# Where GpSimd's decay of the keys to the block's end stands in the attention rounds

## The chip, the cores and the metric

The kernel runs on one core of a Trainium2 chip. The metric is the device time of the program in microseconds (us). Five engines work side by side, each in the order of its own instructions, and meet at semaphores: TensorE (PE; its weight loads are PEld), VectorE (DVE), ScalarE (ACT), GpSimd (POOL) and SyncE (SP, which here only issues transfers).

## The reference, cut to what matters

Three stages follow each other. The first is a linear recurrence per batch and head, with 4 x 8 of them, 768 steps and a head of 48:

```
mag = sqrt(a_re^2 + a_im^2);  scale = min(mag, 0.999) / (mag + 1e-6)
S   = (a * scale)[t] * S + outer(k[t], v[t])      # complex state, 48 x 48
y[t] = q[t] @ Re(S)
```

Its rows, 3072 tokens of 384 values, go through a mixture of 8 experts (each token to one expert, 384 tokens an expert, `relu(x @ w1) @ w2`), and that through `(x @ w_a * x @ w_b) @ w_out`. The change is in the first stage alone; one operation of it, the low part of `w_out`, belongs to the third.

## The kernel before, in words

The recurrence is computed in chunks of 128 steps. There are 24 chunks `g` (4 batches, 6 chunks each), with all 8 heads side by side in the 384 columns. Decays are products of magnitudes, so the kernel sums their logarithms with a matmul and takes the exponential; the rotations are cosines and sines of summed phases.

`pipeline` (L308) runs each engine over the chunks. After `start` there is a loop of 11 iterations `it`, each with two rounds: `body` with `u = 0` (the first round) and `body` with `u = 1` (the second). Two last bodies without preparation follow. A round works at three depths at once: `late` is chunk g (its output), `mid` is chunk g+1 (its scores and its state), `pre` is chunk g+2 (its decays, rotated queries and keys). Beside them a fourth kind of work, `prep`, makes logarithms, angles and phases for pairs of chunks, `m = it+1` to `it+4`, 128x768 at a time. The order within a round is written out by hand for each engine.

GpSimd's round, before: for each half of the heads, `decay_qk` (L442) multiplies queries and keys by their decays and `rotate` (L449, L450) by cosine and sine; then for each half `decay_to_end` (L475) multiplies the rotated keys by `to_end`, the decay to the end of the block of 64, into `kxt`. In the second round `split_wo_low` (L482) then makes the low part of one tile of the output weights. All of these read and write SBUF.

What touches these:

- ScalarE's `decays` (L530) makes `dec` (L533, L534) and `to_end` (L539) for `pre`. There is one buffer `to_end`: L539 of a chunk waits for `kxt_made` of the chunk before. In the first round `decays` stands behind `copy_turned` (L527, L528), `cosines` (L608), `arctan` (L613) and a table load (L630). In the second round it stands behind `copy_turned` only, and ahead of the squares (L582, L588) and the second `copy_turned`.
- TensorE's round: `turn` (L738, into `ps_t`), the logits (L863), `sum_mids` and `sum_ends` (L746, L750; the first waits for `log_made`), the near products (L797, L808, L819), `turn` of the other half, L829, `sum_phase` (L771 to L773, which waits for `ends_made`, that is for L539), the output (L841, L847), products and span sums (L797, L758, L808), the state (`add_to_state`, L782, which waits for `kxt_made` of `mid`), the turned output (L857) and L819, L829.
- VectorE's round: in the second one it begins with `log_twice_capped` (L1034, "the doubled log", `twice_made`). Then come `scale` (L965, L978; reads PSUM), the second step of the state (L996, L1000), `square_sum` (L1015), `scale` of the other half and `reduce_phase` (L1062, L1066). It ends with `left_side` (L1048), `invert` (L1026, L1028), `ratio` (L1072), `log_decay` (L1042, "the log", `log_made`) and `mask` (L1009). The first round has `angle` (L1056), the state steps, `denominator` (L1021) and the first step of `mid` (L986, L990) ahead of its `mask`.
- SyncE waits for `wo_low` at the end of an iteration and then issues the next tile of output weights and four loads of `a`.

After the last body GpSimd makes the constants of the routing; a barrier at the block's end separates the attention from the experts.

Of the kernel before, what the change touches and what calls it, by code (L numbers as in the profile page):

```python
# [71 lines left out]
def ev(g, per, k, back=0):  # L72


    return g * per + ((2 - back) * per + k)
# [52 lines left out]
def attention(nc, ctx, t, q, k, v, a_re, a_im, w_gate, w_out, x_dram, logits):  # L128
# [39 lines left out]
    def first_constants(pool):  # L168
        step(pool, nc.gpsimd.memset(half_pi[:], PI / 2))
        step(pool, nc.gpsimd.memset(eps[:], 1e-6))  # L170
        step(pool, nc.gpsimd.memset(ident[:], 0.0))
        select(pool, ident[:], [[-1, P]], 0, 1, fill=1.0, op=ALU.not_equal)
        step(pool, nc.gpsimd.memset(tri_turns[:], 2 / PI))
        select(pool, tri_turns[:], [[1, P]], 0, -1)
        step(pool, nc.gpsimd.memset(tri_half[:], 0.5))
        select(pool, tri_half[:], [[1, P]], 0, -1)
        step(pool, nc.gpsimd.memset(last_row[:], 1.0))
        select(pool, last_row[:], [[0, P]], -(P - 1), 1)
        pool.sem_inc(const_made, 1)
# [3 lines left out]
    def sum_constants(pool):  # L183
        blocks = lambda x: x[:].rearrange("p (b i) -> p b i", i=W0)

        step(pool, nc.gpsimd.memset(tri_pos[:], 1.0))
        select(pool, blocks(tri_pos), [[-W0, NB], [0, W0]], -half, 1)
        select(pool, blocks(tri_pos), [[W0, NB], [1, W0]], 0, -1)
        step(pool, nc.gpsimd.memset(tri_neg[:], -1.0))
        select(pool, blocks(tri_neg), [[W0, NB], [0, W0]], half - 1, -1)  # L190
        select(pool, blocks(tri_neg), [[-W0, NB], [-1, W0]], -1, 1)
        step(pool, nc.gpsimd.tensor_tensor(to_mid[:], tri_pos[:], tri_neg[:], ALU.add))

        step(pool, nc.gpsimd.memset(mid_to_end[:], 1.0))
        select(pool, blocks(mid_to_end), [[-W0, NB], [0, W0]], -half, 1)
        select(pool, mid_to_end[:].rearrange("p (h i) -> p h i", i=C), [[C, P // C], [0, C]], C - 1, -1)
        step(pool, nc.gpsimd.memset(end_bias[:], 0.0))
        step(pool, nc.gpsimd.memset(end_bias[C:P, :].rearrange("p (b c) -> p b c", b=B)[:, :, NCH - 1:NCH], -1e4))
        pool.sem_inc(const_made, 1)
# [24 lines left out]
    with ExitStack() as inner:  # L224
# [52 lines left out]
        s = {n: inner.enter_context(nc.semaphore("r_" + n)) for n in per}  # L277
# [3 lines left out]
        r_pass = inner.enter_context(nc.semaphore("r_pass"))  # L281
# [10 lines left out]
        def after(name, g, k=1, back=0):  # L292

            return ev(g, per[name], k, back)

        def credit(eng, *made):
            for n in made:
                eng.sem_inc(s[n], (1 if n in ("logits_summed", "logits_copied") else 2) * per[n])

        def after_loads(g, u, n):  # L300

            return g * (8 * n) + (16 - 8 * u) * n
# [22 lines left out]
        with nc.Block(no_gpsimd_drain=True) as block:  # L325
# [93 lines left out]
            def of_tile(x, tile):  # L419
                return x[:, tile, :] if isinstance(tile, int) else \  # L420
                    x[:, bass.ds(tile, 1), :].rearrange("p o n -> p (o n)")

            def twice(x):
                x = x.rearrange("p (h d) -> p h d", d=D)
                return x.unsqueeze(2).broadcast_to([P, x.shape[1], 2, D])

            def halves(x):
                rows = x[:, :, 0:D]
                part, head, last = (list(n) for n in rows.ap)
                return bass.AP(rows.tensor, rows.offset, [part, head, [IM, 2], last])  # L430

            @block.gpsimd
            def _(pool):
                credit(pool, "qk_decayed", "rotated", "kxt_made", "wo_low")

                def decay_qk(g, u, hf):
                    if hf == 0:
                        pool.wait_ge(s["decays_made"], after("decays_made", g))
                        pool.wait_ge(qk_loaded[u], after_loads(g, u, 2))
                        pool.sem_inc(r_pass, 1)  # L440
                    cs = slice(HH * D * hf, HH * D * hf + HH * D)
                    nc.gpsimd.tensor_tensor(qk_dec[:, :, cs], qk[:, u, :, cs], dec[:, :, cs], ALU.mult  # L442
                                            ).then_inc(s["qk_decayed"], 1)

                def turn_by(u, hf):
                    hs = slice(HH * hf, HH * hf + HH)
                    cs = slice(HH * D * hf, HH * D * hf + HH * D)
                    by = cos_sin[:, u, :, cs].rearrange("p i (h d) -> p h i d", h=HH)
                    nc.gpsimd.tensor_tensor(halves(rot[:, 0, hs, :]), twice(qk_dec[:, 0, cs]), by, ALU.mult)  # L449
                    nc.gpsimd.tensor_tensor(halves(rot[:, 1, hs, :]), twice(qk_dec[:, 1, cs]), by, ALU.mult  # L450
                                            ).then_inc(s["rotated"], 1)

                def rotate(g, u, m, hf):
                    pool.wait_ge(s["qk_decayed"], after("qk_decayed", g, hf + 1))
                    if hf == 0:
                        pool.wait_ge(s["sines_made"], after("sines_made", m))
                    pool.wait_ge(s["turned"], after("turned", g, hf + 1, back=1))
                    pool.sem_inc(r_pass, 1)
                    turn_by(u, hf)

                def rotate_first(hf):
                    pool.wait_ge(s["qk_decayed"], after("qk_decayed", 0, hf + 1))
                    if hf == 0:
                        pool.wait_ge(first_sines, 1)
                    turn_by(0, hf)

                def decay_to_end(g, u, hf):
                    hs = slice(HH * hf, HH * hf + HH)
                    cs = slice(HH * D * hf, HH * D * hf + HH * D)
                    pool.wait_ge(s["rotated"], after("rotated", g, hf + 1))  # L470
                    if hf == 0:
                        pool.wait_ge(s["ends_made"], after("ends_made", g))
                        pool.wait_ge(s["added"], after("added", g, 1, back=2))
                    pool.sem_inc(r_pass, 1)
                    nc.gpsimd.tensor_tensor(halves(kxt[:, u, hs, :]), halves(rot[:, 1, hs, :]),  # L475
                                            twice(to_end[:, cs]), ALU.mult).then_inc(s["kxt_made"], 1)

                def split_wo_low(tile):
                    pool.wait_ge(s["wo_high"], after("wo_high", tile, 1))
                    pool.sem_inc(r_pass, 1)  # L480
                    high, low = (of_tile(w, tile) for w in wo)
                    nc.gpsimd.tensor_tensor(low, wo_raw[:], high.bitcast(F32), ALU.subtract).then_inc(s["wo_low"], 1)  # L482

                def keys_and_queries(g, u, m):
                    for hf in range(2):
                        decay_qk(g, u, hf)
                        rotate(g, u, m, hf)
                    for hf in range(2):
                        decay_to_end(g, u, hf)

                def start():
                    sum_constants(pool)
                    other_constants(pool)
                    pool.wait_ge(zeroed, 1)
                    for hf in range(2):
                        decay_qk(0, 0, hf)
                    for hf in range(2):
                        rotate_first(hf)
                    for hf in range(2):
                        decay_to_end(0, 0, hf)  # L500
                    keys_and_queries(1, 1, 0)

                def body(late, mid, pre, prep):
                    u, m1, m2, m3, m4, parity, other, it = prep or (None,) * 7 + (G // 2 - 1,)
                    if pre:
                        keys_and_queries(*pre, m1)
                    if late and late[1] == 1:
                        split_wo_low(it)

                first_constants(pool)  # L510
                pipeline(pool, start, body)
                constants_of_route(pool, step, t)

# [1483 lines left out]
```

## Time and profile before

| what | value |
|---|---|
| median of 3 runs | 1156.14 us (1156.01 to 1156.51) |
| profiled execution, its own time | 1154.99 us |
| its span | 1153.0 us |
| mean granted TensorE clock in it | 0.974 |
| PE busy in the span | 1066.3 us (92%) |
| DVE busy | 835.8 us (72%) |
| ACT busy | 517.5 us (45%) |
| POOL busy | 476.1 us (41%) |

The attention takes the first 413 us of the span, the experts the rest. The shares are means over both. A timeline row reads: start, duration, engine, line, operation, output <- inputs, shapes, number of instructions merged, and in brackets the idle time before it with what ended it. Starts of neighbouring instructions of one engine overlap a little, so the step from one start to the next is the time that one costs.

### The profile page before, as it was taken

Reading aid. Unit: us, or ns where it says so; the run is one execution under the profiler, and the core shown is the slowest. Engines: PE = TensorE matmul, PEld = TensorE weight load, DVE = VectorE, ACT = ScalarE, POOL = GpSimd, SP = SyncE. Lnnn points to the kernel's source line nnn. Section 1 sums busy time; section 2 is a strip of 40 time slices with the busy share of each in tenths; the row PEclk is TensorE's granted clock in tenths of the full one; section 3 lists DMA queues with packets and bytes.
Section 4 is the critical chain, followed back from the end, with each engine's and each line's share of the span. In section 5 each row is a group of like instructions: output and inputs, shape, how many; then the busy total and the mean of one; then the engine's idle time right before and its main releaser. Section 6 shows DMA issues by size and latency. Waiting matters only on the chain.

```text
span 1153.0 us, 36491 instructions
## 1 busy us (share of the span) xinstructions
PE 1066.3 (92%) x14125; PEld 979.4 (85%) x14125; DVE 835.8 (72%) x1792; ACT 517.5 (45%) x963; POOL 476.1 (41%) x468
## 2 busy tenths in 40 slices
PE   1799999999999934999999999999999999999997
PEld 1588777787777733999999999999999999999997
DVE  5899999999999957784774774774774774874221
ACT  6767777776777541313423423323323323323422
POOL 6576666666766433812402502502502502502401
PEclk9999999999999965999999999999999999999999
DMA  6244333444433352122021021021021021030000
GB/s 130 58 85 88 81 74 84 89 89 89 87 82 74 86 179 94 47 75 75 7 84 60 7 90 53 7 98 46 8 103 39 14 104 32 14 112 24 15 7 21
DMA packets 171922, 75.20 MB, mean 65 GB/s; under 512 B 148336, under 2 KB 166512, under 8 KB 171888
## 3 DMA queue, kind: packets, MB, share of 16 engines
q1 hardware_dynamic: 168816, 65.30, 21.7%
q0 software_dynamic: 3072, 9.44, 2.5%
q8 instruction: 22, 0.36, 0.1%
q14 instruction: 12, 0.10, 0.0%
HBM read 65.29 MB, written 9.44 MB: 65 GB/s over the span
## 4 chain that ended last, share of the span: by engine, by line
PE 58%; DVE 4%; issue 1%; DMA 1%; ACT 0%; POOL 0%; SPq 0%; DVEq 0%; POOLq 0%; ACTq 0%
PE tb L1932 26%; PE acc L1578 7%; PE acc L1580 7%; PE acc L1579 7%; PE tb L1578 2%; PE tb L1579 2%; PE tb L1580 2%; DVE slot L1292 1%; PE ps_r L1491 1%; DMA w1s<-in_moe_w 1%; PE tb L1885 0%; PE tb L1561 0%; PE tb L1886 0%; PE tb L1889 0%; DVE thr L1284 0%
## 5 line engine op out<-in xcount | busy, mean ns | idle before, releaser
L1758 ACT CAST ab_high<-ab 128x384 fp32r<-128x384 f32 x96 | 49.2, 513 | 223.9 <-DVE ab L1841 208.1
L1626 POOL TENSOR_TENSOR w_low<-w1s,w_high 128x384 fp32r<-128x384 f32 x64 | 65.7, 1035 | 144.0 <-ACT w_high L1703 144.0
L1841 DVE TENSOR_TENSOR ab<-tb,a_sb 128x384 f32<-128x384 f32 x96 | 53.4, 556 | 98.9 <-PE tb L1932 93.6
L1551 POOL DMA_INDIRECT xg<-x_rows,tok_next x24 | 25.8, 1075 | 219.9 <-issue 190.1
L1932 PE MATMUL tb<-x_high,wb_high 128*128 128x384 f32 x288 | 99.7, 346 | 0.0
L1844 DVE TENSOR_TENSOR ab_low<-ab,ab_high 128x384 fp32r<-128x384 f32 x96 | 54.1, 564 | 60.0 <-ACT ab_high L1758 60.0
L1932 PE MATMUL tb<-x_high,wa_high 128*128 128x384 f32 x288 | 97.5, 338 | 0.0
L1578 PE MATMUL acc<-wo_high,ab_high 128*128 128x384 f32 x288 | 97.0, 337 | 0.4 <-DVE ab_low L1844 0.4
L1932 PE MATMUL tb<-x_high,wa_low 128*128 128x384 f32 x288 | 96.9, 337 | 0.0
L1580 PE MATMUL acc<-wo_high,ab_low 128*128 128x384 f32 x288 | 96.5, 335 | 0.0
L1932 PE MATMUL tb<-x_high,wb_low 128*128 128x384 f32 x288 | 96.5, 335 | 0.0
L1579 PE MATMUL acc<-wo_low,ab_high 128*128 128x384 f32 x288 | 96.5, 335 | 0.0
L1754 ACT COPY a_sb<-tb 128x384 f32<-128x384 f32 x96 | 46.1, 480 | 110.4 <-PE tb L1932 104.6
L442 POOL TENSOR_TENSOR qk_dec<-qk,dec 128x384 f32<-128x384 f32 x48 | 50.8, 1060 | 102.2 <-ACT dec L534 101.8
L978 DVE TENSOR_TENSOR x<-ps_t,span_dec 112x512 f32<-112x512 f32 x144 | 89.9, 678 | 0.0
L1632 POOL TENSOR_TENSOR w_low<-w2s,w_high 128x384 fp32r<-128x384 f32 x64 | 71.5, 1117 | 41.4 <-ACT w_high L1714 41.2
L1292 DVE TENSOR_TENSOR slot<-best,thr 128x768 bf16<-128x768 f32 x80 | 86.8, 1104 | 0.9
L1774 DVE SCALAR_TENSOR_TENSOR hid_low<-tb,hid_high 128x384 fp32r<-128x384 f32 x64 | 35.5, 554 | 60.7 <-ACT hid_high L1740 59.9
L475 POOL TENSOR_TENSOR kxt<-rot,to_end 128x384 f32<-128x384 f32 x48 | 71.2, 1502 | 0.0
L1578 PE MATMUL acc<-hid_high,w_high 128*128 128x384 f32 x192 | 67.2, 350 | 0.6 <-DVE hid_low L1774 0.6
L1932 PE MATMUL tb<-x_low,wa_high 128*128 128x384 f32 x288 | 65.5, 335 | 0.0
L1932 PE MATMUL tb<-x_low,wb_high 128*128 128x384 f32 x288 | 65.5, 335 | 0.0
(314 smaller groups left out, 3068.3 us busy)
## 6 DMA issues: line engine op xcount, KB each, us to landing
w1s<-in_moe_w SPq DMA_DIRECT2D x8, 1536.0 KB, 6.4
w2s<-in_moe_w SPq DMA_DIRECT2D x8, 1152.0 KB, 9.5
a_re_in<-in_a_re SPq DMA_DIRECT2D x32, 192.0 KB, 2.9
a_im_in<-in_a_im SPq DMA_DIRECT2D x32, 192.0 KB, 3.7
qk<-in_q SPq DMA_DIRECT2D x26, 192.0 KB, 2.7
qk<-in_k SPq DMA_DIRECT2D x26, 192.0 KB, 3.3
vv<-in_v SPq DMA_DIRECT2D x48, 96.0 KB, 2.9
x_rows<-ysb SPq DMA_DIRECT2D x24, 192.0 KB
```

What stands on the lines that cost most here:

```text
L442: nc.gpsimd.tensor_tensor(qk_dec[:, :, cs], qk[:, u, :, cs], dec[:, :, cs], ALU.mult).then_inc(s["qk_decayed"], 1)
L475: nc.gpsimd.tensor_tensor(halves(kxt[:, u, hs, :]), halves(rot[:, 1, hs, :]), twice(to_end[:, cs]), ALU.mult).then_inc(s["kxt_made"], 1)
L978: nc.vector.tensor_tensor(view(xw[n][:, hs, :]), mixed, by, ALU.mult).then_inc(s[f"scaled{w}"], 1)
L1292: ins = v.tensor_tensor(above[:, gs, :], scores, thresholds_of, ALU.is_ge)
L1578: nc.tensor.matmul(out_ap, left[0], right[0], start=start, stop=False)
L1579: nc.tensor.matmul(out_ap, left[0], right[1], start=False, stop=False)
L1580: return nc.tensor.matmul(out_ap, left[1], right[0], start=False, stop=stop)
L1626: nc.gpsimd.tensor_tensor(w1p[1][:, f % NW1, :, :], w1_tile(f), w1p[0][:, f % NW1, :, :].bitcast(F32), ALU.subtract).then_inc(s["w1_low"], 1)
L1632: nc.gpsimd.tensor_tensor(w2p[1][:, f % 2, :], w2s[:, f, :], w2p[0][:, f % 2, :].bitcast(F32), ALU.subtract).then_inc(s["w2_low"], 1)
L1841: nc.vector.tensor_tensor(ab[:, f % 2, :], tb[(2 * f + 1) % 4][:, 0:CAP], a_sb[:, f % 2, :], ALU.mult).then_inc(s["ab_made"], 1)
L1844: nc.vector.tensor_tensor(abp[1][:, f % 2, :], ab[:, f % 2, :], abp[0][:, f % 2, :].bitcast(F32), ALU.subtract).then_inc(s["ab_low"], 1)
L1932: mm = nc.tensor.matmul(tb[(2 * f + m) % 4][:, 0:CAP], w[:, k, :], x[:, k, :], start=(n == 0), stop=(n == len(terms) - 1))
```

## The change

GpSimd's `keys_and_queries` is split in two. Between the rotation and `decay_to_end` GpSimd now waits: in the first round for `twice_made` of pair `m3`, in the second for `log_made` of pair `m2`. In the second round `split_wo_low` still follows `decay_to_end`, so it comes behind the wait too. A pass over `r_pass` (a semaphore count, no work) comes along with each wait. `start` and the two last bodies keep the order without waits.

```diff
-                def keys_and_queries(g, u, m):
+                def queries_and_keys(g, u, m):
                     for hf in range(2):
                         decay_qk(g, u, hf)
                         rotate(g, u, m, hf)
+
+                def keys_to_end(g, u):
                     for hf in range(2):
                         decay_to_end(g, u, hf)
...
-                    keys_and_queries(1, 1, 0)
+                    queries_and_keys(1, 1, 0)
+                    keys_to_end(1, 1)
...
                     if pre:
-                        keys_and_queries(*pre, m1)
+                        queries_and_keys(*pre, m1)
+                    if u == 0:
+                        pool.wait_ge(s["twice_made"], after("twice_made", m3))
+                    if u == 1:
+                        pool.wait_ge(s["log_made"], after("log_made", m2))
+                    if pre:
+                        pool.sem_inc(r_pass, 1)
+                        keys_to_end(*pre)
                     if late and late[1] == 1:
                         split_wo_low(it)
```

## Rows read from the trace of the kernel before

**Rows 1.** Windows: busy us (and instructions) of each engine, granted clock, DMA share, GB/s.
```profile
180.00:210.00 30.00, 29.02 (x804) 23.89 (x802) 28.81 (x40) 22.23 (x40) 20.63 (x17) 1.00 0.38 82
```

**Rows 2.** Waits, 45 to 395 us: us in total, times, longest us.
```profile
PE ps_e L746 <- DVE log_r L1042: 7.4, 10, 0.8
```

**Rows 3.** Timeline of VectorE, end of a second round.
```profile
202.85 1.13 DVE L1048 TENSOR_SCALAR left<-a_re_in 128x768 bf16 x1
203.91 1.76 DVE L1026 TENSOR_TENSOR den<-den,den_inv 128x768 f32<-128x768 f32 x1
...
207.47 1.55 DVE L1072 TENSOR_TENSOR arc<-a_im_in,den_inv 128x768 f32<-128x768 f32 x1
208.95 0.94 DVE L1042 SCALAR_TENSOR_TENSOR log_r<-log_twice,log_mag_eps 128x768 f32<-128x768 f32 x1
```

**Rows 4.** Timeline of GpSimd, the same stretch.
```profile
202.56 1.01 POOL L450 TENSOR_TENSOR rot<-qk_dec,cos_sin 128x384 f32<-128x384 f32 x1
203.53 3.00 POOL L475 TENSOR_TENSOR kxt<-rot,to_end 128x384 f32<-128x384 f32 x2
206.50 1.71 POOL L482 TENSOR_TENSOR wo_low<-wo_raw,wo_high 128x384 f32 x1
```

**Rows 5.** Timeline of VectorE while GpSimd is idle.
```profile
52.90 0.95 DVE L1026 TENSOR_TENSOR den<-den,den_inv 128x768 f32<-128x768 f32 x1
...
54.88 0.96 DVE L1072 TENSOR_TENSOR arc<-a_im_in,den_inv 128x768 f32<-128x768 f32 x1
55.75 0.55 DVE L1048 TENSOR_SCALAR left<-a_re_in 128x768 bf16<-128x768 f32 x1
```

**Rows 6.** Timeline of TensorE, from the turn to the phase sum, four rounds.
```profile
85.95 1.08 PE L738 MATMUL ps_t<-ident,rot 128*112 128x128 f32 x8 [0.31 <-issue]
...
92.58 0.91 PE L771 MATMUL ps_e<-theta,tri_turns 128*128 128x384 f32 x2
...
116.16 1.08 PE L738 MATMUL ps_t<-ident,rot 128*112 128x128 f32 x8 [0.24 <-issue]
...
192.67 1.09 PE L738 MATMUL ps_t<-ident,rot 128*112 128x128 f32 x8
...
198.53 0.91 PE L771 MATMUL ps_e<-theta,tri_turns 128*128 128x384 f32 x2
...
207.54 1.08 PE L738 MATMUL ps_t<-ident,rot 128*112 128x128 f32 x8 [0.24 <-issue]
...
214.42 0.91 PE L771 MATMUL ps_e<-theta,tri_turns 128*128 128x384 f32 x2
```

**Rows 7.** Timeline of ScalarE, last instruction of `decays` in two first rounds.
```profile
91.85 0.59 ACT L539 ACTIVATE to_end<-ps_e,end_bias 128x384 f32<-128x384 f32 x1
...
182.99 0.58 ACT L539 ACTIVATE to_end<-ps_e,end_bias 128x384 f32<-128x384 f32 x1
```

**Rows 8.** Timeline around the second round's start: VectorE, GpSimd, TensorE.
```profile
193.57 0.94 DVE L1034 SCALAR_TENSOR_TENSOR log_twice<-log_mag 128x768 f32 x1
...
196.32 1.01 POOL L442 TENSOR_TENSOR qk_dec<-qk,dec 128x384 f32<-128x384 f32 x1 [3.10 <-ACT dec L534]
...
196.88 0.87 DVE L996 SCALAR_TENSOR_TENSOR decayed<-state,going_on,span_dec 112x384 f32<-112x384 f32 x1
...
204.72 0.69 PE L758 MATMUL ps_e<-spans,log_r 128*64 128x66 f32 x16
```

**Rows 9.** Timeline of GpSimd in the start: two pairs of keys.
```profile
39.65 1.99 POOL L475 TENSOR_TENSOR kxt<-rot,to_end 128x384 f32<-128x384 f32 x2
...
48.76 3.41 POOL L475 TENSOR_TENSOR kxt<-rot,to_end 128x384 f32<-128x384 f32 x2
```

**Rows 10.** Timeline of TensorE after the loop.
```profile
395.05 0.69 PE L797 MATMUL ps_s<-qd,kd 112*64 112x64 f32 x16 [1.44 <-DVE scores L1009]
...
397.33 1.91 PE L738 MATMUL ps_t<-ident,rot 128*112 128x128 f32 x8 [0.21 <-DVE x L978]
```

**Rows 11.** Timeline of TensorE, one first round of the loop.
```profile
270.96 1.50 PE L746 MATMUL ps_e<-log_r,to_mid 128*128 128x384 f32 x2 [0.77 <-DVE log_r L1042]
```

## The prediction

> **What bounds the kernel now.** I read the page's slices first, then the windows of the attention, the waits there, and the timelines of one iteration engine by engine. The attention's loop has two nearly full engines: in 30 us VectorE is busy for 28.81 and TensorE for 29.02 [rows 1]. Which one decides is told by the waits: VectorE waits for nobody to speak of, while TensorE waits ten times, 7.4 us in total, for the log L1042 [rows 2]. The reader should see that this wait comes once an iteration, at the first round's start, and that it is short: TensorE has only about 0.75 us to win there. The experts behind the attention are bound by TensorE with their own operations and see nothing of the change but an earlier start.
>
> Why is the log late? At the second round's end VectorE does L1048, L1026, L1028, L1072 and L1042 from 202.85 to 209.89 [rows 3], while GpSimd turns and decays keys until 208.21 [rows 4]. The same operations with GpSimd idle take 0.95, 0.96 and 0.55 us instead of 1.76, 1.55 and 1.13 [rows 3, 5]. L1042, which begins when GpSimd has ended, takes 0.94. The two engines hold each other up, and GpSimd pays too: 3.00 us for a pair of keys against 1.99 [rows 4, 9].
>
> **The second round's wait.** GpSimd's last rotation still ends at 203.57 [rows 4], so L1048 is held as before and then takes its free time; everything behind it is free. From about 203.6: L1048 0.5, L1026 and L1028 at steps of 0.98 (from 52.90 over one instruction to 54.88 it is 1.98 for both [rows 5]), L1072 0.87 (to 55.75), L1042 0.94. That ends the log at 203.6 + 0.5 + 1.98 + 0.87 + 0.94 = 207.9 instead of 209.89, 2.0 us earlier if the round reaches this point on time. The next part takes up to 0.6 of it back.
>
> Behind the wait stand two key operations, `split_wo_low` and, after them, the next `decay_qk`. They start near 208.5 and need 3 x 1.0 us, to 211.5. The next `decay_qk` had been waiting for ScalarE's decays until 213.84 (one period of 30.46 behind 183.38, after 5.63 us of idle time), so 2 us of cover remain. L539 of the next first round, which needs these keys, begins at 213.45, again 2 us later. TensorE needs them only in L782, some 10 us later. SyncE's queue is held behind `wo_low`: its loads go out about 3.3 us later, over 4.4 us, and end near 216; its next wait was over at 219 anyway, and these loads are read 10 us after that. I cost all of it at nothing; with the 2 us of cover gone it would be 1 to 1 on the chain.
>
> **The first round's wait.** L1021 and L986 of VectorE are slowed there by keys (1.49 and 1.36 us; free about 1.0 and 0.54), but TensorE's L782 and L829 stand ahead of the next two VectorE instructions, L990 and the mask, and end at 191.79 and 192.74. The mask begins at 192.94 already. So this wait gives VectorE 0.1 us at most: it then waits for TensorE. What does it cost? The keys start behind L1034 [rows 8], at about 194.4 + 0.28 (the delay from L534's end to L442's start in the timeline is 183.10 to 183.38), and take between 1.99 and 3.41 us [rows 9]. I take 1.99, since beside them VectorE now runs only L965 and L978, which read PSUM and last 0.68 us whether GpSimd works or not. So `kxt` is there at 196.7, and L539, which has one buffer, starts at 196.8 instead of 195.95. TensorE needs its result at 198.53 [rows 6]: 1.1 us are left. Queued behind L539 on ScalarE are the squares and the second copy; they move by 0.5 us past their cover, so L1015 comes 0.4 us late. `decay_qk` now starts at 196.7 (before 196.32) and catches L996 from its beginning.
>
> What the row shows: L996 took 0.87 us when it began 0.56 us into L442 [rows 8] and 0.62 in the first round, where GpSimd was idle. The Trainium skill (SBUF — State Buffer, "Who interferes with whom") says that whoever issues first takes the shared ports for the whole instruction and the other fully blocks. By the nearest row the hold is some 0.25 us; by that rule it is up to 0.7 us for L996, and L1015 could be blocked by a rotation as well, 1.0 us more.
>
> I carry both ends, 0.4 to 1.4 us late at L1015. The deadline is TensorE's L758 at 204.72 [rows 8], which needs the phase of L1066; that ended at 202.94. Even 1.4 us late it is 204.34, in time. The log then ends between 208.1 and 208.5. TensorE's logits end at 209.26, so L746 no longer waits: the wait of 0.75 us goes in each case.
>
> **What is late next.** Not VectorE. L771 needs L539 of the first round. From the turn L738 to L771 TensorE alone needs 5.86 us (192.67 to 198.53), but today it takes 6.88 (207.54 to 214.42) [rows 6]. ScalarE starts at the turn too and goes without a gap through L527, L528, L608, L613, the table load, L533, L534 to L539, which ends 5.6 us after L527 began. This chain holds none of the log in it. Its length shows in the first passage: there the log cost only 0.53 us of waiting, L539 ended at 92.44 [rows 7], L771 started 0.14 us behind it, and from the turn it was 6.63 us. In the steady state L539 ends at 183.57 and L771 starts 0.39 later [rows 7]. So the passage falls from 6.88 to 6.63 and no further: 0.25 us an iteration. The first iteration confirms it as a period: from 85.95 to 116.16 is 30.21 us [rows 6], the others have 30.46.
>
> **The sum.** Ten passages from a second to a first round. The first already goes at 6.63: 0. Eight go from 6.88 to 6.63: 2.0 us. One, at 270.96, has a low clock (L746 takes 1.50 for 0.91 [rows 11]) and reaches L771 late by its own work, so ScalarE doesn't bind: it gets back the 0.77, say 0.8 us. After the loop there is no table load and no phase sum. There L797 waited 1.44 us for the mask behind the log [rows 10]. The mask comes 1.4 to 1.8 us earlier, and then ScalarE's copy of the keys, done at 393.82, binds: L797 starts at 393.96, 1.1 us earlier. VectorE's L965 and L978 start at 393.4 instead of 394.81, so the turn L738 follows 1.4 us earlier: 1.4 us. Then the clock: from L738 to L841 TensorE ran at the lower level after 2.0 us of gaps (1.44, 0.39, 0.21), L738 with 1.91 for 1.08 us [rows 6, 10], with L829 and L841 (1.62 for 1.14) about 1.5 us. With gaps of 0.8 us it may keep 2.4 GHz, since nine of ten passages with 0.8 to 1.0 us of gaps kept it. Between 0 and 1.5 I take 0.75, as one passage of such a length did lose it. Together 2.0 + 0.8 + 1.4 + 0.75 = 4.95 us. GpSimd's routing constants follow ScalarE's last copy and so the same chain; the whole gain arrives at the barrier and passes to the experts.
>
> Against the profiled execution, 1154.99 (span 1153.0 and 1.99 around it), that gives 1150.0. The median of the runs is 1.15 above it, so I predict 1151.2.
>
> **The rivals.**
>
> TensorE alone binds (0.08). If ScalarE's chain isn't the limit, passages fall to 5.86 plus the loop's 0.1: 9 x 0.9, 0.7 in the first, and 2.9 behind the loop, 11.7 us, so 1144.5. For it speaks that VectorE would be early enough; against it, the gapless ScalarE queue.
>
> The second round swallows it (0.18). The late squares and held L996, L1015 push L1066 past 204.6, or VectorE meets GpSimd elsewhere, and the passage stays as it is. What remains is the end behind the loop and chance in the clock, 0 to 2.3 us: 1155. That the change doesn't separate the engines at all belongs here; the operations would keep their 1.5 to 1.8 us. Against it: GpSimd can't start keys before the log by construction.
>
> ScalarE's late L539 in the second round decides (0.12), slower. It counts as soon as it ends after 198.39, that is when the pair of keys takes over 3.0 us. With 3.41 [rows 9] L539 ends at 198.8, L771 is 0.4 late, L1066 then ends at 205.0 and L758 is another 0.3 late: 0.7 lost against 0.25 gained, in eleven iterations 5 us, less 1.4 behind the loop: 1159.5. Against it: the 3.41 stood beside two-input VectorE operations, which are absent now.
>
> **How the numbers follow.** The forecast, ScalarE's chain binds, has 0.62. Its own range is 1148.5 (the clock is kept everywhere, 1.6 more at 270) to 1153.5 (one more loss of clock). The range given, 1147.5 to 1155.8, takes in most of the swallowed case too and leaves out the far rivals. What a measurement can tell here is 0.2%, 2.3 us. Faster by more: 0.58 of the forecast, 0.08 of the first rival and 0.02 of the second, 0.68. Within: 0.20. Slower: 0.12.
>
> **What would show it.** L1026, L1028 and L1072 of the second round at 0.95 us and L1048 ended by GpSimd's rotation as before; the wait of L746 for the log gone, and in its place TensorE idle 0.5 to 0.8 us before L771, released by ScalarE's L539; turn to turn 30.21 us; L539 in the second round released by the keys. A turn-to-turn time at 29.5 or an unchanged 30.46 makes the forecast wrong, as does TensorE waiting for L539 in the second round.

## The result and the profile after

The changed kernel takes 1150.66 us (median of 5, 1149.94 to 1151.84), the kernel before 1156.14 (5 runs, 1155.83 to 1156.61): ratio 0.9952, interval 0.9938 to 0.9967, so 5.5 us or 0.48% faster. In a second series of runs it was 1150.59 against 1156.23, 0.9947 (0.9934 to 0.9961). The profiled execution took 1150.92, with a span of 1149.0 us.

In the lines of after, every line of ScalarE, TensorE and VectorE stands ten higher: L738 of before is L748, L539 is L549, L1042 is L1052. The lines of GpSimd that are named keep theirs. In the kernels of the experiments the numbers differ by a few lines again; what is written and read (`to_end<-ps_e`) tells which instruction it is.

First the waits of the changed kernel, 45 to 395 us (us in total, times, longest us):

```profile
POOL kxt L475 <- DVE log_r L1052: 55.4, 11, 5.0
POOL kxt L475 <- DVE log_twice L1044: 54.5, 11, 6.9
...
ACT to_end L549 <- POOL kxt L475: 11.0, 11, 1.0
...
PE ps_e L781 <- ACT to_end L549: 6.5, 10, 0.7
...
DVE mag L1025 <- ACT im L598: 4.8, 11, 0.4
```

The log has vanished from TensorE's waits. In its place stands another one of almost the same size, for ScalarE's L549: 6.5 us where [rows 2] had 7.4. GpSimd's two new waits, 110 us in total, cost nothing by their length. Only what they hold up counts.

The same in order of time, TensorE at one passage from the second to the first round, which answers to [rows 6]:

```profile
178.42 1.08 PE L748 MATMUL ps_t<-ident,rot 128*112 128x128 f32 x8 [0.24 <-issue]
179.34 0.80 PE L873 MATMUL ps_y<-wg,xt 128*128 128x8 f32 x6
179.99 0.89 PE L756 MATMUL ps_e<-log_r,to_mid 128*128 128x384 f32 x2
...
185.04 0.91 PE L781 MATMUL ps_e<-theta,tri_turns 128*128 128x384 f32 x2 [0.64 <-ACT to_end L549]
...
208.62 1.08 PE L748 MATMUL ps_t<-ident,rot 128*112 128x128 f32 x8 [0.24 <-issue]
```

L756 follows the logits at once. From the turn to the phase sum it is 6.62 us (before 6.88), from turn to turn 30.20 (before 30.46).

VectorE at the second round's end, which answers to [rows 3]:

```profile
205.36 0.55 DVE L1058 TENSOR_SCALAR left<-a_re_in 128x768 bf16 x1
205.82 0.95 DVE L1036 TENSOR_TENSOR den<-den,den_inv 128x768 f32<-128x768 f32 x1
206.81 0.96 DVE L1038 SCALAR_TENSOR_TENSOR den_inv<-den,den_inv 128x768 f32<-128x768 f32 x1
207.89 0.96 DVE L1082 TENSOR_TENSOR arc<-a_im_in,den_inv 128x768 f32<-128x768 f32 x1
208.77 0.95 DVE L1052 SCALAR_TENSOR_TENSOR log_r<-log_twice,log_mag_eps 128x768 f32<-128x768 f32 x1
```

4.4 us instead of 7.0: every operation has the duration that it had with GpSimd idle [rows 5]. More than half of the 2.7 us doesn't arrive, though. The turn came at 192.67 before and at 193.75 here, so 1.08 has to be taken off to compare: the log ends at 208.64 on the old scale, 1.25 us earlier than 209.89. The rest was lost at the same round's start: on the old scale these five operations begin 1.4 us later than before, as the next rows explain (VectorE, ScalarE and GpSimd):

```profile
197.96 1.38 DVE L1006 SCALAR_TENSOR_TENSOR decayed<-state,going_on,span_dec 112x384 f32<-112x384 f32 x1
...
200.36 1.63 DVE L1025 SCALAR_TENSOR_TENSOR mag<-mag,im 128x768 f32<-128x768 f32 x1 [0.43 <-ACT im L598]
```

```profile
198.15 0.58 ACT L549 ACTIVATE to_end<-ps_e,end_bias 128x384 f32<-128x384 f32 x1 [1.01 <-POOL kxt L475]
```

```profile
195.99 1.98 POOL L475 TENSOR_TENSOR kxt<-rot,to_end 128x384 f32<-128x384 f32 x2 [4.77 <-DVE log_twice L1044]
197.92 1.01 POOL L442 TENSOR_TENSOR qk_dec<-qk,dec 128x384 f32<-128x384 f32 x1
```

The keys, now behind the doubled log, end at 197.97. GpSimd's next L442 starts just ahead of L1006, which takes 1.38 us instead of 0.87 [rows 8]. L549 waits 1.01 us for the keys, the squares behind it come late, and L1025, which adds them, starts late and takes 1.63 us instead of 0.96.

Where the 4.0 us between the two profiled spans lie, by three marks on TensorE (last turn of a loop iteration, last logits):

| stretch | before | after | difference |
|---|---|---|---|
| to the first turn at a loop's end | 85.95 | 87.77 | +1.82 |
| ten iterations, turn to turn | 305.70 | 302.39 | -3.31 |
| last turn to the start of the last logits | 19.81 | 17.41 | -2.40 |
| the rest, the experts | 741.54 | 741.43 | -0.11 |

### The profile page after: what moved, and what is told of

The parts are those of the page before. It is cut to its first block, busy times and chain, and to the rows that moved or that the text cites. A ratio compares the mean times of both kernels' runs of the same rounds, so it can differ in the third digit from the quotient of the medians.

```text
span 1149.0 us, 36535 instructions
## 1 busy us (share of the span) xinstructions
PE 1064.8 (93%) x14125; PEld 978.2 (85%) x14125; DVE 819.2 (71%) x1792; ACT 517.0 (45%) x963; POOL 442.0 (38%) x468
## 4 chain that ended last, share of the span: by engine, by line
PE 58%; DVE 4%; DMA 1%; issue 1%; ACT 0%; POOL 0%; SPq 0%; DVEq 0%; POOLq 0%; ACTq 0%
PE tb L1942 26%; PE acc L1588 7%; PE acc L1590 7%; PE acc L1589 7%; PE tb L1588 2%; PE tb L1589 2%; PE tb L1590 2%; DVE slot L1302 1%; PE ps_r L1501 1%; DMA w1s<-in_moe_w 1%; PE tb L1571 0%; DVE thr L1294 0%; PE tb L1895 0%; PE tb L1896 0%; PE tb L1899 0%
## 5 line engine op out<-in xcount | busy, mean ns | idle before, releaser
L475 POOL TENSOR_TENSOR kxt<-rot,to_end 128x384 f32<-128x384 f32 x48 | 49.6, 1055 | 109.9 <-DVE log_r L1052 55.4
L442 POOL TENSOR_TENSOR qk_dec<-qk,dec 128x384 f32<-128x384 f32 x48 | 56.3, 1175 | 28.9 <-ACT dec L544 28.6
```

## The experiments

**The second round's wait alone**, and **the first round's alone.** Each leaves out two lines of the change, the first one these:

```diff
-                    if u == 0:
-                        pool.wait_ge(s["twice_made"], after("twice_made", m3))
```

> The second round's wait (for the log) alone. Theory A: the same turn-to-turn time as the full change, 30.2 to 30.3 us, TensorE released at L771 by ScalarE's L539 with 0.65 us of idle time, no wait for the log; in sum 1150.7 us within 1. L1006's counterpart in the second round back at 0.87 us and no wait of L539 for the keys there. Rival B (both waits carry a part): 1152 to 1154 us.

The second one leaves out these:

```diff
-                    if u == 1:
-                        pool.wait_ge(s["log_made"], after("log_made", m2))
```

> The first round's wait (for the doubled log) alone, no wait in the second round. Theory A (the second round's wait brings the log forward; the first round's wait brings nothing, because VectorE then waits for TensorE): L1042's log still comes late, TensorE keeps its wait of about 0.75 us for it once an iteration, turn to turn stays near 30.5 us, in sum 1156 us or up to 2 us more, since the keys now hold L539 and L996 of the second round. Rival B (both waits carry a part of the gain): turn to turn near 30.35 and 1153 to 1154 us.

The second round's wait alone: 1150.41 us, before in the same series 1155.17, ratio 0.9955 (0.9937 to 0.9973). That is the whole change's gain. From turn to turn it took 30.21 us. Its log ended at 207.67, the turn began at 207.42, and TensorE uses the log 1.57 us behind the turn (178.42 to 179.99 in the rows above): 1.3 us to spare, against 0.5 with both waits.

```profile
206.72 0.95 DVE L1050 SCALAR_TENSOR_TENSOR log_r<-log_twice,log_mag_eps 128x768 f32<-128x768 f32 x1
```

In its waits the keys stand behind the log and TensorE behind ScalarE, as in the full change:

```profile
POOL kxt L475 <- DVE log_r L1050: 51.1, 11, 4.6
...
PE ps_e L779 <- ACT to_end L547: 6.5, 10, 0.7
```

The first round's wait alone: 1176.79 us, ratio 1.0182 (1.0156 to 1.0209), 32.54 us from turn to turn. Both theories missed this, mine by 19 us. The wait that I called free costs 2.1 us an iteration where the other doesn't make up for it. In its profile TensorE waits for the log twice as long as before, 0.8 us more:

```profile
185.10 1.08 PE L746 MATMUL ps_t<-ident,rot 128*112 128x128 f32 x8 [0.24 <-issue]
188.40 1.10 PE L754 MATMUL ps_e<-log_r,to_mid 128*128 128x384 f32 x2 [1.58 <-DVE log_r L1050]
217.64 1.08 PE L746 MATMUL ps_t<-ident,rot 128*112 128x128 f32 x8 [0.24 <-issue]
220.95 0.91 PE L754 MATMUL ps_e<-log_r,to_mid 128*128 128x384 f32 x2 [1.60 <-DVE log_r L1050]
```

All of the 2.1 us lies between the first round's turn and the second round's: 17.66 us (185.10 to 202.76), where the kernel before takes 15.58 (177.09 to 192.67). TensorE's clock isn't the reason. It fell in some of these iterations (L754 took 1.10 above), but those whose granted clock was 1.00 take 32.4 to 32.5 us too; those at 0.95 take 32.5 to 32.9.

**Where that loss comes from.** ScalarE's hold at the one buffer `to_end` was taken away by a second one, in the kernel with the first round's wait alone.

```diff
-        to_end = sbi("to_end", [P, HD])
+        to_end = sbi("to_end", [P, 2, HD])
...
-                    act.wait_ge(s["kxt_made"], after("kxt_made", g, 2, back=1))
+                    act.wait_ge(s["kxt_made"], after("kxt_made", g, 2, back=2))
```

> The first round's wait alone, which took 32.5 us from turn to turn, with two buffers for the decay to the end, so that ScalarE doesn't wait for the keys. Theory G (the loss comes through ScalarE: L539's hold delays the squares and L1015): the wait of 1.0 us at L539 goes, VectorE's wait for the square of 0.43 us goes, turn to turn falls by 0.3 to 0.6 us, and by more if that chain is all of it. Theory H (the loss comes from VectorE and GpSimd meeting at other instructions: L996 held by the later decay_qk, and more two-input instructions held in the first round): 32.0 to 32.5 us stay, some 1172 us or more.

1172.23 us, ratio 1.015 (1.0127 to 1.0173). The third to tenth iterations take 32.2 to 32.6 us: some 0.2 us fell, 1.8 or more stay. Theory H holds. The wait at L539 is gone and L1015 free again (0.96 us), but VectorE's instructions that GpSimd holds are now others. (L994, L998 and L1004 here are L986, L990 and L996 of before.) Its timeline, in the first round:

```profile
189.13 1.35 DVE L994 TENSOR_TENSOR decayed<-state,span_dec 112x384 f32<-112x384 f32 x1
190.61 0.56 DVE L998 TENSOR_TENSOR state<-decayed,ps_u 112x384 f32<-112x384 f32 x1
191.31 1.50 DVE L1004 SCALAR_TENSOR_TENSOR decayed<-state,going_on,span_dec 112x384 f32<-112x384 f32 x1
```

and in the second:

```profile
204.03 1.39 DVE L1004 SCALAR_TENSOR_TENSOR decayed<-state,going_on,span_dec 112x384 f32<-112x384 f32 x1
```

Before, L994's and L1004's counterparts took 0.55 and 0.62 us in the first round and L1004's 0.87 in the second. VectorE loses 0.8 and 0.9 us there and 0.5 in the second. With a later log VectorE's state steps come later too, and in the first round they fall beside GpSimd's L442 and L449, which start when ScalarE is ready and not when VectorE is. Each of the two is then held by one of GpSimd's instructions, so lateness of VectorE breeds more of it. From log to doubled log it is 16.3 us there against 15.1 before, although `denominator` and L994's second call run free and save 1.4 us. Most of what they save is lost in waiting: VectorE stands 0.40 us for TensorE's state product and 0.53 for its near products, since TensorE in turn stood 0.43 and 0.68 us for VectorE's `x` and `phase`. That this chain of holds is all of the 1.8 us is read from these rows; no run takes the two holds away by themselves.

**ScalarE's chain, shortened.** In the full change the cosines move from the first round's head to the second round's end, and `start` gets one call of its own.

```diff
                     if u == 0:
-                        cosines(m1)
                         arctan(m2)
...
+                    if u == 1:
+                        cosines(m2)
```

> The full change, and ScalarE's cosines moved from the first round (between the turned copies and the decays) to the end of the second round. Theory A (ScalarE's chain from the turn to L539 sets the passage now): the chain loses 0.84 us, the first turned copy starts 0.4 us later, so the passage from the turn to the phase sum falls from 6.63 to about 6.3 us, turn to turn from 30.21 to 29.9, in ten passages 3 us: 1147.5 us. Rival C (TensorE's own work or VectorE's log binds already): no change, 1150.7 us.

1146.64 us, ratio 0.9931 (0.9914 to 0.9947), 29.84 us from turn to turn: 3.8 us faster than the second round's wait alone in the same series (4.0 than the change in its own), and by its median the fastest kernel here. TensorE waits for L549 no longer, but for VectorE's `x` at the second turn, and VectorE has waited for ScalarE's first copy:

```profile
176.20 1.08 PE L750 MATMUL ps_t<-ident,rot 128*112 128x128 f32 x8 [0.24 <-issue]
...
181.07 1.08 PE L750 MATMUL ps_t<-ident,rot 128*112 128x128 f32 x8 [0.27 <-DVE x L990]
...
182.45 0.91 PE L783 MATMUL ps_e<-theta,tri_turns 128*128 128x384 f32 x2
...
206.04 1.08 PE L750 MATMUL ps_t<-ident,rot 128*112 128x128 f32 x8 [0.24 <-issue]
```

```profile
178.45 0.69 DVE L977 TENSOR_TENSOR qs<-ps_t,span_dec 112x512 f32<-112x512 f32 x1 [0.43 <-ACT qd L537]
```

```profile
176.92 0.93 ACT L618 ACTIVATE cos_sin<-cos_sin,half_pi 128x768 f32<-128x768 f32 x1
177.76 0.57 ACT L537 COPY qd<-ps_t 112x512 f32<-112x512 f32 x1
```

The moved cosines run until 177.85, so the first copy L537 starts 1.56 us behind the turn instead of 1.19 in the full change. The second turn comes 4.87 us behind the first instead of 4.53. The passage from the turn to the phase sum is 6.25 us (6.62 before the move), and TensorE's own work in it is 5.86. So 0.84 us were taken out of ScalarE's chain and 0.37 came back at its head: it is still ScalarE that holds TensorE up, by way of VectorE.

> The second round's wait alone, with ScalarE's cosines moved as in the experiment before. Theory A: as the full change with the cosines moved, 29.9 us from turn to turn and 1147.5 us. If VectorE's log is the next limit there (it has only 0.35 us to spare with both waits), this one has more to spare, since VectorE isn't held in the second round by late keys, and is faster than the experiment before by up to 1 us.

With the second round's wait alone and the cosines moved: 1148.81 us (1146.06 to 1150.93), 0.994 (0.9921 to 0.9959), and the same 29.84 us from turn to turn. So the log isn't the next limit: this kernel has more of it to spare and is no faster. The two can't be told apart by these runs (1146.31 to 1148.8 and 1146.06 to 1150.93).

**ScalarE's chain, lengthened**, in both kernels, by one copy of 128x768 between the table load and the decays of the first round.

```diff
                         to_exp()
+                        nc.scalar.copy(scratch[:], tri_turns[:].unsqueeze(1).broadcast_to([P, 6, P]))
```

> The full change with one more ScalarE copy of 128x768 into an unused tile in the first round, between the table load and the decays. Theory A (ScalarE's chain sets the passage): all of it counts, turn to turn 30.21 + 0.75 to 0.85 = 31.0 us, in ten passages 8 us: 1158.7 us. Rival C (TensorE or VectorE sets it): up to 0.3 us an iteration, 1151 to 1154 us.

> The kernel before with the same additional ScalarE copy. Theory A: of 0.75 to 0.85 us the first 0.25 are hidden behind the late log, so turn to turn 30.46 + 0.55 = 31.0 us, the same as the full change with the copy: the gain within the loop is gone, and 1161 us leaves only what the change wins behind the loop. Rival C (the two kernels have different limits that a longer ScalarE chain doesn't join): the distance of 5.5 us between them stays.

The full change became 1158.27 us (1.0015, 1.0003 to 1.0027), the kernel before 1160.58 (1.0036, 1.0022 to 1.005), in the series in which the two unchanged ones took 1150.59 and 1156.23. From turn to turn both take 30.94 us; the copy moves what follows it by 0.74. Theory A had 31.0. Of the 5.6 us between the two kernels 2.3 are left, and 1.9 of these stand behind the loop (17.80 us against 19.73 from the last turn to the last logits). The kernel before, with the copy, still has its wait for the log:

```profile
211.92 1.08 PE L740 MATMUL ps_t<-ident,rot 128*112 128x128 f32 x8 [0.24 <-issue]
214.43 0.91 PE L748 MATMUL ps_e<-log_r,to_mid 128*128 128x384 f32 x2 [0.80 <-DVE log_r L1044]
219.28 0.91 PE L773 MATMUL ps_e<-theta,tri_turns 128*128 128x384 f32 x2 [0.39 <-ACT to_end L540]
242.87 1.08 PE L740 MATMUL ps_t<-ident,rot 128*112 128x128 f32 x8 [0.24 <-issue]
```

TensorE waits 0.80 us for the log, as long as ever, and this wait is worth nothing: the full change with the copy has no wait for the log and the same 30.94 us. Behind it stands another wait, of 0.39 us, for ScalarE; without the log's it is 1.37 us long, and in both kernels L773 or its counterpart starts 7.36 us behind the turn. This is the plainest row of the study. The size of a wait isn't its price.

**How much the log has to spare.** The low part of the output weights, in the full change, ahead of the second round's wait instead of behind the keys.

```diff
+                    if late and late[1] == 1:
+                        split_wo_low(it)
                     if u == 0:
                         pool.wait_ge(s["twice_made"], after("twice_made", m3))
...
-                    if late and late[1] == 1:
-                        split_wo_low(it)
```

> The full change, but the low part of the output weights made ahead of the log's wait, beside VectorE again. Theory A (the log has about 0.35 us to spare before TensorE asks for it, and TensorE 0.65 more before ScalarE's L539 lets it go on): L1058 (left) or the inverse is held by one GpSimd instruction, the log comes about 1.0 us later, TensorE waits some 0.6 us for it, but the phase sum starts when it did; turn to turn 30.2 to 30.3 us, in sum 1150.7 to 1151.7 us. Rival D (each microsecond of the log counts): one us an iteration, 1160 us.

1150.27 us, ratio 0.9946 (0.9932 to 0.996), the change itself 1150.59 in the same series. L1058 took 1.11 us instead of 0.55, the log came 0.5 us later (1.0 was expected), L756 began 0.13 us later behind its turn (0.6 was expected), and turn to turn stayed at 30.2 to 30.3. So what the change's words name last, the weights behind the keys, carries nothing of the gain. Only behind the loop did it show in the profile: TensorE had gaps of 0.76, 0.39 and 0.18 us and then the lower clock (the turn took 1.95 us instead of 1.08). The median doesn't show it.

**The clock behind the loop.** In the kernel before, two matmuls without use filled TensorE's gap.

```diff
+                    if mid and not pre:
+                        pe.wait_ge(s["spans_made"], after("spans_made", G - 1, 2))
+                        pe.wait_ge(s["reduced"], after("reduced", G // 2, 2))
+                        for n in range(2):
+                            nc.tensor.matmul(ps_e1[:, 0:HD], tri_turns[:], theta[:, n, :], start=True, stop=True)
```

> The kernel before with two matmuls (128x384, results unused) put on TensorE right behind the loop, where it waited 1.44 us for the mask. The wait itself stays. Theory A (part of what the change wins behind the loop is TensorE's clock, kept at 2.4 GHz when the gaps are short): the granted clock from 394 to 404 us is 1.00 instead of 0.83, L738 there takes 1.08 instead of 1.91 us, and the stretch from the last turn of the loop to the last logits falls from 19.8 to 18.3 us; the sum goes down by 1 to 1.5 us. Rival F (the clock there has nothing to do with the gap): 0.83 and 19.8 us stay.

1153.48 us against 1154.51, ratio 0.9987 (0.9975 to 1.0000): 1.0 us in the median, at the edge of what 12 runs tell. The profile is clearer. The windows of 394 to 404 us in the kernel before, then in this one (busy us of each engine, clock, DMA share, GB/s):

```profile
394.00:404.00 10.00, 8.07 (x282) 7.25 (x283) 8.41 (x15) 1.55 (x3) 0.00 (x0) 0.83 0.50 108
```

```profile
394.00:404.00 10.00, 8.76 (x300) 7.54 (x299) 7.96 (x14) 1.55 (x3) 0.00 (x0) 1.00 0.49 112
```

The clock was kept at its higher level, the turn took 1.08 us, and from the last turn to the last logits it was 18.60 us instead of 19.81: 1.2 us, of the 1.5 that I had put on it. The filled stretch is as long as before (5.63 us from the last turn of the loop to the next one, 5.68 in the kernel before), so it is the clock and not the wait.

## Why the prediction was right, and where not

Forecast were 1151.2 us in a range of 1147.5 to 1155.8; measured 1150.66.

**The bound.** That the log held TensorE up, but only down to ScalarE's chain behind it, was right, in the passage shown to the hundredth: 6.62 us from turn to phase sum (6.63 forecast), 30.20 from turn to turn (30.21), a wait of 0.64 in the place of 0.77. The experiments show the chain from two sides: 0.74 us more on ScalarE give 30.94 in both kernels; 0.84 less at one place, with 0.37 more at its head, give 29.84. What gave it away was one passage of the kernel before in which the log was less late than in the others [rows 6, 7]. One reading of the chain was off and enters nothing: from L527 to the end of L539 it is 5.3 us, not 5.6. In the kernel before the turn begins at 177.09, L527 at 178.28, and L539 ends at 183.57 [rows 7]:

```profile
178.28 0.59 ACT L527 COPY qd<-ps_t 112x512 f32<-112x512 f32 x1 [0.36 <-PE ps_t L738]
```

With the 0.14 us to L771 that makes 1.19 + 5.29 + 0.14 = 6.62 us from the turn.

**The rivals.** "TensorE alone binds" falls with the wait for L549. "The second round swallows it" falls with the log 1.25 us earlier. "ScalarE's late L539 decides" falls for the full change: L549 there ended 0.88 us before TensorE used it, where I had 1.1. Yet the first round's wait has a price, and alone it makes the kernel 1.8% slower. My mechanism for that was the wrong one. It named ScalarE's hold, which a second buffer showed to be worth about 0.2 us of 2.1; the rest stays without it, and the rows put it on VectorE held by GpSimd at other instructions.

**The first round's wait.** "0.1 us at most" of gain is right: the mask L1019 begins 0.25 us behind the second round's turn (194.00, 193.75), and it was 0.27 before; the change is as fast without this wait. "In time for all that follows" held only because the other wait gives VectorE its time back. Of the two ends that I carried for L1015, 0.4 and 1.4 us late, the far one came: it started 0.75 us later, was held for 0.67 by GpSimd's L450, and ended 1.4 us later. The near end came from a row in which VectorE had met GpSimd's instruction half way (0.87 us for 0.62). Met at its beginning, with 0.97 us of L442 still to run, L1006 took 1.38, 0.76 more than free. The rule of the Trainium skill (SBUF — State Buffer, "Who interferes with whom") is that the loser blocks for the whole instruction. This trace agrees with it but for some 0.2 us: held were 0.76 of 0.97 us here, and 0.25 of 0.45 in [rows 8]. (The free 0.62 stood beside a GpSimd that wasn't idle throughout: L442 ended at 184.64 and L449 began at 184.97, behind VectorE's L996 at 184.60.)

**The second round's wait.** The five operations came to their free durations, as forecast. The log was due between 208.1 and 208.5 and ended at 208.64 on that scale, 0.1 us outside. One detail of the working was off: L1058 isn't ended by GpSimd's rotation any more, since VectorE comes so late that the rotation has ended. What stands behind the wait, keys and weights, was hidden by ScalarE's decays as costed: 1.84 us of cover remain before L442, of the 2 forecast.

**The sum.** In the profiled executions: in the loop -3.3 us (forecast -2.8), of which 1.6 is a fall of the clock at 270 us [rows 11] that this execution didn't have, where I had put 0.8 on that passage. The other nine passages give 1.7, forecast were 2.0. Behind the loop it is -2.4 (forecast -2.15): the turn there comes 1.3 us earlier (1.4 forecast) and the clock gives the rest, on which I had put half of 1.5; the experiment shows the clock as 1.2. The ordinary passages of this execution take 30.2 to 30.3 us, and why the later ones take 0.1 more isn't settled. The start took 1.8 us more, which no step of the forecast has. It is the execution, as far as these profiles tell: the phase sum there took 1.62 us instead of 0.88 in both profiles of the change, and in one of a kernel with the same start as before:

```profile
33.10 1.62 PE L771 MATMUL ps_y<-theta,tri_turns 128*128 128x384 f32 x2 [1.33 <-DVE phase L1071]
```

That is the kernel before with TensorE's gap filled behind the loop, whose start is untouched; its first turn came at 87.29 us and not at 85.95. In the second profile of the change it came at 87.29 too. So the profiled execution of before was a lucky one in its start, and unlucky at 270 us. These two, the kernel with the filled gap and the second profile of the change, make the better pair for the loop. Neither has a fall of the clock in it, and their ten iterations take 303.96 and 301.98 us, 2.0 apart, where nine passages at the forecast's 0.25 give 2.25.

The distance of the medians, 5.5 us, is larger than what can be pointed at: 2.0 in the loop and 2.2 to 2.4 behind it. The remaining 1.1 to 1.3 us are not located. The clock in the loop, which fell once in the profile of before and not in those of the change, may be part of it; no run tests that. So it was partly luck that 1151.2 came within 0.6 us: it carries halves for the clock and 1.15 us for the chance of the profiled execution.

## What to carry to other kernels

A wait's price is the distance to the next thing that is late, not its length; look for the one repetition in which the wait was shorter and see what didn't move. When an instruction is moved out of one engine's way, look whom it meets where it lands: an instruction of VectorE that GpSimd's can hold up costs most where GpSimd's has just begun (0.76 us here, 0.25 where it was half over). When work is moved out of a chain, look whether it now stands at the chain's head: the moved cosines gave 0.37 of their 0.84 us back. And try each half of a change alone: here one half carries all of the gain, and the other costs 2 us an iteration if it stands by itself.

## What the runs showed of the hardware that wasn't expected

Whether TensorE's clock falls behind short gaps differs between executions of one code, and between kernels whose gaps add up to the same. In the loop of before it fell once, at 270 us behind a gap of 0.77 us like those of the other iterations; in the profile of the kernel with the filled gap, whose loop is the same, it didn't. Behind the loop, gaps of 1.44, 0.39 and 0.21 us, and also of 0.76, 0.39 and 0.18, were followed by the lower level; gaps of 0.26, 0.27 and 0.21 were not, and neither were 0.96, 0.15 and 0.21 with the cosines moved, as long in sum as the second set. Two matmuls without use were enough to keep it in the kernel before, and gave back 1.2 us.

In the start of the program, before any of the changed instructions, the same matmul took 0.88 us in four of the twelve profiles and 1.62 in eight. In the kernel before and the one that differs from it only behind the loop, the first turn came at 85.95 us with 0.88 and at 87.29 with 1.62. It isn't the only thing that varies there: the change's two profiles, both with 1.62, have 87.77 and 87.29, and a granted clock of 0.85 and of 1.00 in their first 30 us.
